# One core, masked attention and two expert layers: three changes of order around VectorE, ScalarE and the routing logits

### What does this kernel compute?

```python
mask = q_bucket[:, :, :, None] == k_bucket[:, :, None, :]
scores = np.where(mask, scale * np.matmul(q, k.transpose(0, 1, 3, 2)), -1e9)
attn = np.exp(scores - np.max(scores, axis=-1, keepdims=True))
attn = attn / (np.sum(attn, axis=-1, keepdims=True) + 1e-9)
x = np.matmul(attn, v)                        # then to (1536, 512)
...
out[mask] = gate_w[mask, None] * (np.maximum(x[mask] @ w1[e], 0.0) @ w2[e])     # layer 1: best expert
...
logits = x @ w_gate                           # layer 2: the two best experts
noisy_logits = logits + np.log1p(np.exp(x @ w_noise)) * noise
out[mask] += top2_w[mask, k, None] * (np.maximum(x[mask] @ w1[e], 0.0) @ w2[e])
```

### What was edited?

K's second low part is made at step 4 of a pair where it was made at step 5. The inverses of the row sums leave `weigh`, which waits for TensorE's back products, and are made at step 2 of the next pair (second half) and at step 10 (first half). Expert 1 of the first layer takes the order that expert 0 had: each eviction of hidden values, then one split, and the remaining four splits at the end; before, two splits stood ahead of each eviction. The logits of the second layer are made in groups of 4, 4, 3 and 1 tiles and no longer 4, 4, 4; the last two groups' products are issued one after the other, and then their back products.

```diff
+    GROUPS = ((0, 4), (4, 8), (8, 11), (11, 12))
...
                     for i in range(KF // FC):
-                        if E:
+                        if E > 1:
                             split(E + 1, *range(FC * i, FC * (i + 1)))
                         ...
-                        if not E:
-                            split(1, i)
+                        if E < 2:
+                            split(E + 1, i)
                     ...
-                    if not E:
-                        split(1, *range(KF // FC, NCH))
+                    if E < 2:
+                        split(E + 1, *range(KF // FC, NCH))
...
-                elif s in (3, 5):
-                    k_low(n, s // 2 - 1)
+                elif s in (3, 4):
+                    k_low(n, s - 3)
...
-            def weigh(n, hf):
-                b, hp = n // HP, n % HP
+            def invert(n, hf):
                 v_.tensor_scalar(row_inv[:, hf], row_sum[:, n % 2, hf], 1e-9, None, ALU.add).then_inc(inv_a, 1)
                 dve.wait_ge(inv_a, 2 * n + hf + 1)
                 v_.reciprocal(row_inv[:, hf], row_inv[:, hf]).then_inc(inv_b, 1)
+
+            def weigh(n, hf):
+                b, hp = n // HP, n % HP
...
+                    if n and s == 2:
+                        invert(n - 1, 1)
+                    if s == 2 * QC - 2:
+                        invert(n, 0)
                     if n and s % QC == 1:
                         weigh(n - 1, s // QC)
...
-            logits_out(NT // LG - 1)
-            act.wait_ge(logit_ps, NT // LG)
+            logits_out(2)
+            logits_out(3)
+            act.wait_ge(logit_ps, len(GROUPS))
...
-                    logits(NT // LG - 1)
-                    logits_back(NT // LG - 1)
+                    for gr in (2, 3):
+                        logits(gr)
+                    for gr in (2, 3):
+                        logits_back(gr)
```

More of the change, by code:

```diff
@@ L658, in logits_out @@
             def logits_out(gr):
+                t0, t1 = GROUPS[gr]
                 act.wait_ge(lg_ps, gr + 1)
-                a.activation(logT[:, gr * LG * P:(gr + 1) * LG * P], ps[:, LOGIT_T[gr % 2], :], ACT.Copy).then_inc(lg_ev, 1)
+                a.activation(logT[:, t0 * P:t1 * P], ps[:, LOGIT_T[gr % 2], 0:(t1 - t0) * P], ACT.Copy).then_inc(lg_ev, 1)
             act.wait_ge(act_table, 2)
@@ L665, in _ @@
             for t in range(0, NT, 2):
-                if t > LG and t % LG == 2:
+                if t in (6, 10):
                     logits_out(t // LG - 1)
@@ L857, in copy_x2 @@
                     dve.wait_ge(rx_ps, t + 1)
-                    if t >= 2 * LG:
-                        dve.wait_ge(lg_ps, t // LG - 1)
-                    v_.tensor_copy(x2T[t // LG % 2][:, :, t % LG * P:(t % LG + 1) * P],
+                    gr = [t0 <= t < t1 for t0, t1 in GROUPS].index(True)
+                    at_col = (t - GROUPS[gr][0]) * P
+                    if gr >= 2:
+                        dve.wait_ge(lg_ps, gr - 1)
+                    v_.tensor_copy(x2T[gr % 2][:, :, at_col:at_col + P],
                                    ps[:, t % X2_BANKS, :].rearrange("p (k n) -> p k n", n=P)).then_inc(rx_dve, 1)
@@ L1030, in tile_logits @@
                 first_max(0, r_mx, tiles)
+            invert(PAIRS - 1, 1)
             weigh(PAIRS - 1, 0)
@@ L1220, in logits @@
                 def logits(gr):
-                    pe.wait_ge(rx_act, LG // 2 * (gr + 1))
-                    pe.wait_ge(rx_dve, LG // 2 * (gr + 1))
+                    t0, t1 = GROUPS[gr]
+                    W = (t1 - t0) * P
+                    pe.wait_ge(rx_act, (t1 + 1) // 2)
+                    pe.wait_ge(rx_dve, t1 // 2)
                     if gr >= 2:
@@ L1226, in logits @@
                     for kk in range(KD):
-                        last = te.matmul(ps[kk * RT:(kk + 1) * RT, LOGIT_T[gr % 2], :], gate_w[:, kk, :],
-                                         x2T[gr % 2][:, kk, :], start=True, stop=True)
+                        last = te.matmul(ps[kk * RT:(kk + 1) * RT, LOGIT_T[gr % 2], 0:W], gate_w[:, kk, :],
+                                         x2T[gr % 2][:, kk, 0:W], start=True, stop=True)
                     last.then_inc(lg_ps, 1)
@@ L1233, in logits_back @@
                     pe.wait_ge(lg_ev, gr + 1)
-                    for t in range(LG * gr, LG * (gr + 1)):
+                    for t in range(*GROUPS[gr]):
                         last = te.matmul(ps[:, LOGIT, t * 2 * NX:(t + 1) * 2 * NX], logT[:, t * P:(t + 1) * P],
@@ L1249, in routing @@
                         last.then_inc(rx_ps, 1)
-                        if t > LG and t % LG == 1:
+                        if t in (5, 9):
                             logits(t // LG - 1)
-                        if t > LG and t % LG == LG - 1:
+                        if t in (7, 11):
                             logits_back(t // LG - 1)
-                    logits(NT // LG - 1)
-                    logits_back(NT // LG - 1)
+                    for gr in (2, 3):
+                        logits(gr)
+                    for gr in (2, 3):
+                        logits_back(gr)
                 pe.wait_ge(onehot_ready, L + 1)
```

### What does the profiler show before the change?

How to read it: one execution, slowest core, us unless ns; L and a number is a source line. 1 busy time by engine, 2 the same in 40 slices (tenths; PEclk the granted TensorE clock), 3 DMA queues, 4 the chain that set the end, 5 groups by cost and what they waited for, 6 DMA issues and landing times.

```text
span 829.2 us, 13966 instructions
## 1 busy us (share of the span) xinstructions
PE 769.1 (93%) x5312; PEld 631.4 (76%) x5312; DVE 495.2 (60%) x860; ACT 408.8 (49%) x675; POOL 246.3 (30%) x237
## 2 busy tenths in 40 slices
PE   8899999999994998999999938999999999999996
PEld 7666666666762987788888727879799897989795
DVE  6978878887867766565666166525264462536121
ACT  5887877788786354444554123324153351525110
POOL 4000000000000434334333004555456483737341
PEclk9999999999998999999999968999999999999999
DMA  5517212320004776567676504626274573445111
GB/s 182 208 75 248 72 41 100 103 84 20 27 28 152 223 264 217 189 220 235 227 232 201 193 2 129 205 91 218 81 242 151 180 242 132 161 135 175 41 40 39
DMA packets 48552, 120.37 MB, mean 145 GB/s; under 512 B 9682, under 2 KB 11752, under 8 KB 48208
## 3 DMA queue, kind: packets, MB, share of 16 engines
q1 hardware_dynamic: 35320, 87.19, 31.7%
q0 software_dynamic: 10496, 25.53, 9.5%
q10 hardware_dynamic: 2648, 6.43, 2.1%
HBM read 104.09 MB, written 16.61 MB: 146 GB/s over the span
## 4 chain that ended last, share of the span: by engine, by line
PE 75%; DVE 14%; DMA 6%; ACT 3%; issue 2%; POOL 0%; SPq 0%; POOLq 0%; ACTq 0%; DVEq 0%
PE ps L1302 24%; PE ps L1321 23%; PE ps L1153 8%; PE ps L1128 6%; PE ps L1137 5%; DVE row_low L767 4%; DMA raw<-in_moe_w 3%; DVE w_lo L970 2%; PE ps L1290 2%; PE ps L1349 2%; PE ps L1365 2%; DVE probsT L777 1%; DMA rows_Q<-in_q 1%; ACT w_hi L615 1%; PE ps L1166 1%
## 5 line engine op out<-in xcount | busy, mean ns | idle before, releaser
L970 DVE TENSOR_TENSOR w_lo<-raw,w_hi 128x1024 fp32r<-128x1024 f32 x120 | 145.5, 1224 | 43.7 <-ACT w_hi L615 43.1
L615 ACT ACTIVATE w_hi<-raw 128x1024 fp32r<-128x1024 f32 x120 | 125.1, 1056 | 91.9 <-PE ps L1302 58.6
L380 POOL DMA_INDIRECT xm<-x_tokens,ids x40 | 41.2, 1031 | 310.7 <-DVE ids L936 291.6
L1302 PE MATMUL ps<-w_hi,hT_hi 128*128 128x512 f32 (+1 forms) x320 | 128.7, 402 | 3.1 <-DVE hT_lo L981 3.1
L1302 PE MATMUL ps<-w_hi,hT_lo 128*128 128x512 f32 (+1 forms) x320 | 125.5, 392 | 0.0
L1302 PE MATMUL ps<-w_lo,hT_hi 128*128 128x512 f32 (+1 forms) x320 | 125.0, 391 | 0.0
L767 DVE TENSOR_REDUCE row_low<-ps 128x1 f32<-128x768 f32 x96 | 91.2, 950 | 35.6 <-PE ps L1128 35.2
L494 ACT ACTIVATE probs<-ps,exp_in 128x768 f32<-128x768 f32 x96 | 95.2, 992 | 27.4 <-DVE exp_in L771 26.4
L1321 PE MATMUL ps<-xTm_hi,w_hi 128*128 128x224 f32 (+1 forms) x512 | 94.6, 306 | 2.6 <-issue 1.4
L1128 PE MATMUL ps<-K,Q 128*128 128x512 f32 (+3 forms) x384 | 92.4, 363 | 1.4 <-ACT probs L494 1.2
L1321 PE MATMUL ps<-xTm_hi,w_lo 128*128 128x224 f32 (+1 forms) x512 | 93.7, 304 | 0.0
(11 more groups left out here) (217 smaller groups left out, 1042.8 us busy)
## 6 DMA issues: line engine op xcount, KB each, us to landing
raw<-in_moe_w SPq DMA_DIRECT2D x128, 512.0 KB, 4.7
rows_K<-in_k SPq DMA_DIRECT2D x8, 768.0 KB, 4.4
rows_Q<-in_q SPq DMA_DIRECT2D x8, 768.0 KB, 7.0
v<-in_v SPq DMA_DIRECT2D x8, 384.0 KB, 3.3
out<-zero_row ACTq DMA_DIRECT2D x1, 3072.0 KB, 15.7
x_tokens<-x_sb ACTq DMA_DIRECT2D x2, 1536.0 KB, 5.7
x_sb<-x_tokens SPq DMA_DIRECT2D x12, 256.0 KB, 5.3
xm<-x_tokens,ids POOLq DMA_INDIRECT x40, 3.5
```

What stands on the lines that cost most here:

```text
L380: return g.indirect_dma_start(out=dst, out_offset=None, in_=rows, in_offset=bass.IndirectOffsetOnAxis(ap=idx, axis=0), bounds_check=rows.s ...
L615: a.activation(w_hi[E % 2][:, c, :], raw[:, c % RING, :], ACT.Copy).then_inc(split_hi, 1)
L970: v_.tensor_tensor(w_lo[E % 2][:, c, :], raw[:, c % RING, :], w_hi[E % 2][:, c, :].bitcast(f32), ALU.subtract).then_inc(split_lo, 1)
L1302: last = te.matmul(ps[0:rows, bank, :], x_[:, fc, h * P:h * P + rows], w_[par][:, c, w], start=(fc == 0 and i == 0), stop=(fc == KF - 1 an ...
```

### How long did it take before?

| | |
|---|---|
| median of three runs | 829.98 us (829.0 to 830.79) |
| the profiled execution | 830.88 us, span 829.2 us, mean granted TensorE clock 0.979 |
| TensorE busy | 769.1 us (93%) |
| VectorE busy | 495.2 us (60%) |
| ScalarE busy | 408.8 us (49%) |
| chain that ended last, by engine | PE 75%, DVE 14%, DMA 6%, ACT 3%, issue 2% |

### Did it help?

Run time went down by 0.67%.

The kernel became faster: over 20 runs of each the median is 825.04 us after and 830.73 us before, the ratio 0.9933 with a 95% interval of 0.9923 to 0.9944. That is 5.6 us off (4.7 to 6.4). One of the 20 executions after took 4334.96 us and is left out of the ratio.

The account below looks back on a forecast made before the run. The prediction took VectorE to set the pace from step 5 to 9 of an attention pair and TensorE the rest. Its terms, 3.5 + 1.8 + 0.5, or 5.8 us off 830, gave 824.2 us, from 820.8 to 827.6.

Parts of the forecast that it names:

- K's second low part moved into idle time: Attention, pairs 1 to 6: moved one step earlier, where VectorE idles, it ends TensorE's 0.58 us wait; about 0.6 us each, 3.5 us.
- The inverses: Attention: moved from beside VectorE's path into idle places; given nothing beyond some tenths in the last pair.
- Experts 0 to 2: First layer: evictions first end expert 1's wait, but later loads return part in expert 2; 1.8 of 4 us kept.
- The groups of logits: Second routing: three tiles ahead and one behind overlap product, eviction and back products, shortening the chain by about 0.5 us.
- The way it could have ended slower: First-layer experts: later splits put the raw-buffer ring behind, experts 2 to 4 lose 7 us more; 831.7 us.

### Why was the prediction right, and which of its terms were not?

The prediction was 824.2 us, 5.8 us off; measured are 825.04 us, 5.6 us off (4.7 to 6.4). The main cause of the measured outcome is attention: K's second low part and the inverses of the row sums, operations of VectorE, stood on the path that sets the period of a pair (from the first product with V of the pair ahead to its own first). Moving both into VectorE's idle places shortened the period of pairs 1 to 4 from 29.65 to 28.72 us, and attention ended 5.06 us earlier in the trace. With only K's second low part moved the kernel was 2.0 us faster (ratio 0.9976, 0.9962 to 0.9990), with only the inverses moved 1.8 us (0.9978, 0.9968 to 0.9989).

- **K's second low part moved into idle time: 0.6 us a pair for six pairs, 3.5 us. Mechanism right, size somewhat high.** Moved alone it took 0.53 us off the period and 2.88 us off the end of attention. The wait of 0.58 us of TensorE's back products for the bit rows (extra operand rows for the next pair) went, as predicted. The rest of the operation's 0.94 us could not be won, since the bit rows then wait for TensorE's own bit products. The six periods gave 3.1 us; pair 7 then took 0.36 us longer in that trace, where the DMA that places the bit rows came onto the path, and no longer than before in the trace of the whole change.
- **The inverses: nothing but some tenths in the last pair, since TensorE was said to set the rest of the pair. Wrong; this is the step that failed.** The prediction's rows are of one pair only, the sixth (pair 5, counted from 0), in which ScalarE squares tiles between its evictions; there the chain leaves VectorE for ScalarE before the inverses. In the other pairs it stays on VectorE from one reduction through both inverse operations to the next. From the chain before, both inverse operations in pair 4, and ScalarE's square in pair 5 at the same place:

```profile
153.54 0.09 DVE row_inv L782
...
153.65 0.20 DVE row_inv L784
...
183.97 0.36 ACT junk_a L516
```

With the inverses alone moved, the period of pairs 1 to 4 fell from 29.65 to 29.25 us and that of pair 6 to 29.23 us, that of pair 5 only to 29.62 us, and attention ended 2.09 us earlier. Together the two moves gave 0.93 us in pair 4, and there the chain of a period is then TensorE's but for 0.2%: nothing of VectorE is left on it. In pair 5, where ScalarE's squares stay on the path, the period is 29.11 us.
- **Experts 0 to 2: 1.8 us of 4 kept, since later splits delay the loads. Mechanism right, size high.** From the first product of expert 0 to that of expert 5 the trace shows 117.88 us before and 116.57 us after: 1.3 us, or 0.8 us against the shortest of the traces with the old order. Expert 1 went from 25.2 to 23.0 us and expert 2 from 23.9 to 25.3 us. When expert 2 was given the new order as well, expert 2 took 22.9 us, expert 3 took 25.5 us, and the sum stayed at 116.60 us. So the order decides which expert waits for the ring of raw buffers, and hardly how long. With expert 1's order alone the timed ratio was 0.9997 (0.9986 to 1.0009), which is 1.2 us off at most, so this gain rests on the traces and was not shown in the time. An eviction waits for weights that it does not need because it stands behind a split on ScalarE: before, one starts at 334.51, behind a split that waited 2.84 us for its DMA; after, expert 2's second eviction starts at 322.64, behind a split that waited 0.94 us (the first two rows are of before, the last two of after). The Trainium skill, in "PSUM — Partial Sum Buffer", section "Engine vs sequencer instructions", says that ScalarE's and VectorE's queues are strictly first in, first out; this trace agrees with it.

```profile
333.55 1.06 ACT L615 ACTIVATE w_hi<-raw 128x1024 fp32r<-128x1024 f32 x1 [2.84 <-DMA raw<-in_moe_w]
334.51 0.53 ACT L627 ACTIVATE hT_hi<-ps 128x448 fp32r<-128x448 f32 x1
...
321.68 1.06 ACT L616 ACTIVATE w_hi<-raw 128x1024 fp32r<-128x1024 f32 x1 [0.94 <-DMA raw<-in_moe_w]
322.64 0.53 ACT L628 ACTIVATE hT_hi<-ps 128x448 fp32r<-128x448 f32 x1
```

- **The groups of logits: 0.5 us. Right within a tenth.** The stretch from the eviction ahead to the exponential went from 4.66 to 4.25 us, and with the groups changed alone it was 4.25 us again.
- **The way it could have ended slower**, the ring behind for several experts at a cost of 7 us, did not happen: after expert 2 each expert took 22.6 to 22.9 us. The 831.7 us given for it does not follow from the words beside it: with the pairs' gain alone, 830 - 3.5 + 7 is 833.5 us; it comes out only when the experts' 1.8 us is taken off too.

That the sum came so near is in part luck. In the traces the term that was left out (2.1 us for the inverses) outweighs those that were too large (0.6 us in the low part, 0.5 us in the experts, 0.1 us in the routing), so that they show 6.8 us and not 5.8. The medians differ by about 1 us less than the two profiled executions, which brings the result back to the forecast.

What makes that 1 us stays open. One trace shows how an execution can lose as much in attention: that of the kernel with expert 2's order changed as well (825.36 us), whose attention code is that of the whole change. In its first pair the chain goes through the DMA that places Q's bit rows, 3.45 us from issue to landing where the chain after has 2.07 us for it in a later pair; pair 1 took 29.54 us and not 28.73, and attention ended at 253.49, 1.09 us later.

### What carries over to other kernels?

Read the chain in more than one repetition of a loop before calling an operation free: the one that was read here was the exception, and two small operations of 0.33 us together that stood on the path in the other repetitions were worth 2 us. Where an operation that needs nothing stands behind one that waits, move it ahead to a step where its engine idles. The gain ends where the next engine sets the pace; here the trace before had a wait of 0.58 us and the 0.33 us of the inverses, and moving the two gave 0.53 and 0.40 us a pair. Changing the order in which one consumer of a ring of buffers waits moved the wait to the next one here: the whole stretch became shorter by 0.8 to 1.3 us the first time, and by nothing when the next consumer's order was changed too.

### What did the runs show of the hardware that was not expected?

The evictions of 384 and of 128 columns that follow each other on ScalarE took 0.66 us together, from the first's start to the second's end, where one of 512 columns took 0.60 us: cutting an eviction in two cost 0.06 us here. The products of three tiles and of one took 1.07 us together, as the product of four tiles did.

With unchanged first-layer code, the stretch from expert 0 to expert 5 varied from 117.35 to 117.88 us in four traces. The periods of pairs 1 to 4 differ by at most 0.02 us within each of six traces; in the seventh, the one with the DMA of 3.45 us in its first pair, pair 1 took 0.8 us longer than the next three.
